# Two chained mixture-of-experts layers behind attention: earlier scores, tile indices read ahead, tile 2 gathered in place, expert 1's weights in quarters, the last hT in halves

**Profile.** How to read it: one execution, slowest core, us unless ns; L and a number is a source line. 1 busy time by engine, 2 the same in 40 slices (tenths; PEclk the granted TensorE clock), 3 DMA queues, 4 the chain that set the end, 5 groups by cost and what they waited for, 6 DMA issues and landing times.

```text
span 1385.8 us, 22244 instructions
## 1 busy us (share of the span) xinstructions
PE 1282.3 (93%) x7725; PEld 1008.6 (73%) x7725; DVE 979.1 (71%) x2369; ACT 464.5 (34%) x868; POOL 383.1 (28%) x326
## 2 busy tenths in 40 slices
PE   6999569899999999999998859899999999999996
PEld 5888447687888888888887337577777777777784
DVE  2677982776767776776678787878787878786521
ACT  2766752222222222222222042323242424242421
POOL 2244528646706170752000010111111111111110
PEclk9999889999999999999999979999999999999998
DMA  9999547893515152441110033141414141414100
GB/s 215 256 275 253 203 138 273 292 329 110 160 47 160 39 168 69 144 155 47 46 39 24 20 133 111 61 152 39 153 39 152 39 152 43 149 46 145 46 30 19
DMA packets 71016, 172.24 MB, mean 124 GB/s; under 512 B 11752, under 2 KB 30264, under 8 KB 70272
## 3 DMA queue, kind: packets, MB, share of 16 engines
q1 hardware_dynamic: 46576, 108.61, 25.7%
q0 software_dynamic: 12240, 40.02, 9.0%
q10 hardware_dynamic: 12096, 22.19, 4.9%
HBM read 129.42 MB, written 41.37 MB: 123 GB/s over the span
## 4 chain that ended last, share of the span: by engine, by line
PE 74%; DVE 11%; POOL 5%; DMA 5%; issue 3%; ACT 1%; SPq 0%; POOLq 0%; ACTq 0%; DVEq 0%
PE bank L788 52%; PE bank L860 5%; PE bank L806 4%; POOL w_lo L613 3%; PE kv_ps L708 2%; PE o_ps L750 2%; PE bank L926 2%; DMA xst<-x_rows,tok_i 2%; PE bank L853 1%; DMA q_sb<-in_q 1%; DMA x_sorted<-xst 1%; POOL w_hi L611 1%; POOL xst L643 1%; PE bank L843 1%; DMA w_sb<-in_moe_w 1%
## 5 line engine op out<-in xcount | busy, mean ns | idle before, releaser
L1449 DVE SCALAR_TENSOR_TENSOR bank<-bank,factor,wg2b 128x512 f32<-128x512 f32 x336 | 254.5, 758 | 10.4
L1415 DVE TENSOR_TENSOR hT_lo<-bank,hT_hi 128x512 fp32r<-128x512 f32 x150 | 96.5, 684 | 177.2 <-ACT hT_hi L1153 163.7
L1110 ACT ACTIVATE h<-bank 128x512 f32<-128x512 f32 x166 | 99.0, 599 | 296.6 <-PE bank L788 282.7
L788 PE MATMUL bank<-w_hi,xT_hi 128*128 (+1 forms) x600 | 174.3, 411 | 5.8 <-POOL w_lo L613 3.2
L672 POOL DMA_INDIRECT xg<-y_rows,gat_i x40 | 39.5, 987 | 482.7 <-DVE sca_i L1576 371.1
L788 PE MATMUL bank<-w_lo,xT_hi 128*128 (+1 forms) x600 | 171.7, 401 | 0.0
L788 PE MATMUL bank<-w_hi,xT_lo 128*128 (+1 forms) x600 | 167.5, 400 | 0.0
L788 PE MATMUL bank<-w_hi,hT_hi 128*128 (+1 forms) x600 | 161.3, 410 | 6.5 <-DVE score L1452 3.4
L788 PE MATMUL bank<-w_lo,hT_hi 128*128 (+1 forms) x600 | 159.4, 403 | 0.0
L788 PE MATMUL bank<-w_hi,hT_lo 128*128 (+1 forms) x600 | 155.5, 398 | 0.0
L613 POOL TENSOR_TENSOR w_lo<-w_sb,w_hi 128x1024 fp32r<-128x1024 f32 x56 | 134.3, 2399 | 4.5
(11 more groups left out here) (262 smaller groups left out, 1851.8 us busy)
## 6 DMA issues: line engine op xcount, KB each, us to landing
w_sb<-in_moe_w SPq DMA_DIRECT2D x112, 512.0 KB, 5.4
y_rows<-y ACTq DMA_DIRECT2D x43, 256.0 KB
x_sorted<-xst SPq DMA_DIRECT2D x41, 260.0 KB
xg<-x_sorted ACTq DMA_DIRECT2D x41, 260.0 KB
x_rows<-xrow POOLq DMA_DIRECT2D x24, 390.0 KB, 7.1
k_sb<-in_k SPq DMA_DIRECT2D x16, 576.0 KB, 18.8
v_sb<-in_v SPq DMA_DIRECT2D x16, 576.0 KB, 18.5
q_sb<-in_q SPq DMA_DIRECT2D x8, 1152.0 KB, 21.4
```

The lines of the kernel that those rows point to most:

```text
L788: mm = pe.matmul(ps, a[:, i % chunks, :], b[:, i % chunks, cols], start=(i == 0), stop=(i == 3 * chunks - 1))
L1110: act.activation(h[:, half * HALF:(half + 1) * HALF], h_ps[half][:, :], ACT.Copy if short else ACT.Relu).then_inc(s_h, 1)
L1415: dve.tensor_tensor(hT_lo[:, half * 4:(half + 1) * 4, :].rearrange("p a b -> p (a b)"), th_ps[half][:, :], hT_hi[:, half * 4:(half + 1) * ...
L1449: ch.link(dve.scalar_tensor_tensor(out=prod_ps[:, :], in0=y1_ps[t % 2][:, :], scalar=factor[:, t:t + 1], in1=wg2b[:, e, :], op0=ALU.mult, ...
```

**Starting point.**

| | us |
|---|---|
| median of 3 runs (lowest to highest) | 1388.57 (1383.29 to 1390.62) |
| the profiled execution, its own time | 1387.56 |
| its span | 1385.8 |
| TensorE matmul busy | 1282.3 (93%) |
| VectorE busy | 979.1 (71%) |
| ScalarE busy | 464.5 (34%) |
| GpSimd busy | 383.1 (28%) |

**Reference program.**

```python
def _attn_ref(q, k, v, g_norm):            # 8 batches, 8 heads, 576 rows, 64 wide
    kv = np.einsum('bhsd,bhse->bhde', k, v)
    out = np.einsum('bhsd,bhde->bhse', q, kv)
    rms = np.sqrt(np.mean(out * out, axis=-1, keepdims=True) + 1e-06)
    return (out / rms * g_norm)

def _moe_ref(x, w_gate, w_output_gate, w1, w2):   # N=4608, D=512, E=8, F=1024
    logits = x @ w_gate
    e_idx = np.argmax(logits, axis=1)
    ...
    for e in range(E):
        mask = e_idx == e
        h = np.maximum(x[mask] @ w1[e], 0.0)
        ye = h @ w2[e]
        out[mask] = gate_w[mask, None] * eom[mask, e, None] * ye

def _moe2_ref(x, w_gate, w1, w2):          # each expert takes N // E rows at most
    flat = (x @ w_gate).flatten()
    for idx in np.argsort(-flat):          # best score first, while the expert has room
        tok, e = (int(idx) // E, int(idx) % E)
        if assigned[tok] >= 0 or counts[e] >= cap:
            continue
        assigned[tok] = e
        counts[e] += 1
    for e in range(E):
        mask = assigned == e
        out[mask] = np.maximum(x[mask] @ w1[e], 0.0) @ w2[e]
```

**Patch.** It makes these changes. VectorE computes tile 0's scores behind tile 1 and not behind tile 2. TensorE reads the numbers that choose a tile's weight sets, and the count to wait for, one tile ahead. Tile 2 is gathered straight into `xgs[0]` once tile 0's low part is made, with no store and no load; the gathers go in the order 0, 1, 3, 2, 4. Expert 1's weights come in four transfers on semaphores of their own instead of two, and the first goes out ahead of any sorted store. The very last tile's `hT` is made and multiplied in halves, with nine matmuls on constants ahead of it.

```diff
--- before.py
+++ after.py
@@ -276,6 +276,7 @@
         s_xf = [sem(f"first_rows_gathered{i}") for i in range(2)]
         s_xl = [sem(f"sorted_rows_loaded{i}") for i in range(2)]
         s_pl = [sem(f"first_piece_loaded{i}") for i in range(2)]
+        s_p2 = [sem(f"second_weights_loaded{i}") for i in range(PIECES // 2)]
         s_clear = sem("staging_free")
         s_fhi = sem("first_weights_high")
         s_phi = sem("first_weights_high_pool")
@@ -487,8 +488,10 @@
             if not (isinstance(value, int) and value <= 0):
                 eng.wait_ge(s, value)
 
+        DIRECT = 3
+
         def rows_there(t):
-            return (s_xf[t], 16) if t < 2 else (s_xl[t % 2], t // 2 * 16)
+            return (s_xf[t % 2], t // 2 * 16 + 16) if t < DIRECT else (s_xl[t % 2], (t - DIRECT) // 2 * 16 + 16)
 
         @block.sync
         def _(sp):
@@ -514,8 +517,13 @@
                 sp.dma_start(w_sb[:, e, n * KC * F:(n + 1) * KC * F],
                              (w1, w2)[n][e].rearrange("(p c) f -> p (c f)", p=P)).then_inc(s, 16)
 
+            def load_second(i):
+                w, cols = (w1, w2)[i // 2][1], slice(i % 2 * 2 * w_piece, (i % 2 + 1) * 2 * w_piece)
+                sp.dma_start(w_sb[:, 1, i * 2 * w_piece:(i + 1) * 2 * w_piece],
+                             w.rearrange("(p c) f -> p (c f)", p=P)[:, cols]).then_inc(s_p2[i], 16)
+
             def store_sorted(t):
-                i, nth = t % STAGED, (t - 2) // STAGED + 1
+                i, nth = t % STAGED, (t - DIRECT) // STAGED + 1
                 sp.wait_ge(s_xs[i], nth * 16)
                 sp.dma_start(x_sorted[t * P:(t + 1) * P, :], xst[i][:, :]).then_inc(s_xo[i], 16)
 
@@ -536,19 +544,20 @@
             sp.wait_ge(s_fst, 16 * B)
             for i in range(2):
                 sp.wait_ge(s_xf[i], 16)
-            store_sorted(2)
-            load_half(1, 0, s_pl[0])
+            load_second(0)
             store_sorted(3)
+            load_second(1)
             sp.dma_start(wg2b[:, :, :], wg2_rows[:, :, :].to_broadcast([P, E, DM])).then_inc(s_wgb, 16)
             store_sorted(4)
-            load_half(1, 1, s_pl[1])
+            for i in range(2, PIECES // 2):
+                load_second(i)
             for t in range(5, T1):
                 store_sorted(t)
             for e in range(2, E):
                 end = sp.value_load(ends_i[0:1, e - 2:e - 1], min_val=1, max_val=T1 + 1)
                 sp.wait_ge(s_l2, end)
                 for i in range(PIECES):
-                    sp.wait_ge(s_pl[i % 2], ((e - 2) * (PIECES // 2) + i // 2 + 1) * 16)
+                    wait_pos(sp, s_pl[i % 2], ((e - 2) * (PIECES // 2) + i // 2) * 16)
                     load_piece(e % 2, i, w1[e], w2[e], s_pl[i % 2])
 
 
@@ -634,10 +643,12 @@
                 pool.wait_ge(s_xst[n], 16 * B)
 
             def gather_x(t):
-                if t < 2:
-                    dst, s = xgs[t][:, :], s_xf[t]
+                if t < DIRECT:
+                    dst, s = xgs[t % 2][:, :], s_xf[t % 2]
+                    if t >= 2:
+                        pool.wait_ge(s_xlo, t - 1)
                 else:
-                    i, before_t = t % STAGED, (t - 2) // STAGED
+                    i, before_t = t % STAGED, (t - DIRECT) // STAGED
                     dst, s = xst[i][:, :], s_xs[i]
                     wait_pos(pool, s_xo[i], before_t * 16)
                 pool.indirect_dma_start(out=dst, out_offset=None, in_=x_rows[:, :],
@@ -645,11 +656,11 @@
 
             pool.wait_ge(s_route, 1)
             pool.wait_ge(s_fst, 16 * B)
-            for t in range(5):
+            for t in (0, 1, 3, 2, 4):
                 gather_x(t)
             for i in range(PIECES):
-                if i % (PIECES // 2) == 0:
-                    pool.wait_ge(s_pl[i // (PIECES // 2)], 16)
+                if i % 2 == 0:
+                    pool.wait_ge(s_p2[i // 2], 16)
                 if i == 0:
                     pool.wait_ge(s_split, PIECES)
                 split_piece(1, i)
@@ -658,10 +669,10 @@
                 gather_x(t)
             for e in range(2, E):
                 for i in range(PIECES):
-                    pool.wait_ge(s_pl[i % 2], ((e - 2) * (PIECES // 2) + i // 2 + 2) * 16)
+                    pool.wait_ge(s_pl[i % 2], ((e - 2) * (PIECES // 2) + i // 2 + 1) * 16)
                     split_piece(e, i)
             for i in range(STAGED):
-                pool.wait_ge(s_xo[i], len(range(i, T1, STAGED)) * 16 - (16 if i < 2 else 0))
+                pool.wait_ge(s_xo[i], len(range(i, T1, STAGED)) * 16 - (16 if i < DIRECT else 0))
             pool.sem_inc(s_clear, 1)
 
 
@@ -752,9 +763,9 @@
                     mm.then_inc(s_o, 1)
 
 
-            def kept_running(times):
+            def kept_running(times, into=th_ps[1]):
                 for _ in range(times):
-                    pe.matmul(th_ps[1][:, :], ones_h[:, :], ones_h[:, :].unsqueeze(1).to_broadcast([P, 4, P]),
+                    pe.matmul(into[:, :], ones_h[:, :], ones_h[:, :].unsqueeze(1).to_broadcast([P, 4, P]),
                               start=True, stop=True)
 
             pe.wait_ge(s_tot, 1)
@@ -865,8 +876,10 @@
             pe.wait_ge(s_par, 1)
             pe.sem_inc(s_l2, 1)
 
-            def weights_of(t, both):
-                sets = [pe.value_load(tile_par[0:1, i, t:t + 1], min_val=0, max_val=1) for i in range(2)]
+            def sets_of(t):
+                return [pe.value_load(tile_par[0:1, i, t:t + 1], min_val=0, max_val=1) for i in range(2)]
+
+            def weights_of(sets, both):
                 return [w[:, i, :, :] for w, i in zip(both, sets)]
 
             def nothing(i):
@@ -874,13 +887,13 @@
 
             rows_in(0)
             kept_running(2)
+            sets = sets_of(0)
             for t in range(T1 + 1):
                 if t < T1:
-                    w = weights_of(t, w1_both)
+                    w = weights_of(sets, w1_both)
                     if t == 0:
                         pe.wait_ge(s_fhi, PIECES // 2)
                     else:
-                        need = pe.value_load(tile_wait[0:1, t:t + 1], min_val=PIECES, max_val=PIECES * E)
                         pe.wait_ge(s_split, need)
                     for half in range(2):
                         first_in_parts(t, w, half, (s_split, PIECES // 2) if t + half == 0 else None, nothing)
@@ -889,7 +902,11 @@
                 if t == 1:
                     pe.wait_ge(s_split, PIECES)
                 if t > 0:
-                    second_in_parts(t - 1, weights_of(t - 1, w2_both), None, None, nothing)
+                    second_in_parts(t - 1, weights_of(last_sets, w2_both), None, None, nothing)
+                last_sets = sets
+                if t + 1 < T1:
+                    sets = sets_of(t + 1)
+                    need = pe.value_load(tile_wait[0:1, t + 1:t + 2], min_val=PIECES, max_val=PIECES * E)
                 if t < T1:
                     h_turned(t)
 
@@ -1014,7 +1031,18 @@
             y_rows_in(0, 0, 0)
             for kk in range(E):
                 phase(kk // 2, kk % 2)
-            second_in_parts(NT2 + T1 - 1, [split_w[2 + i][1] for i in range(2)], None, None, lambda i: None, True)
+            kept_running(9, h_ps[0])
+            n, w = NT2 + T1 - 1, [split_w[2 + i][1] for i in range(2)]
+            pe.wait_ge(s_y, n)
+            for half in range(2):
+                pe.wait_ge(s_hT, n * 2 + half + 1)
+                pe.wait_ge(s_hlo, n * 2 + half + 1)
+                own = range(half * FC // 2, (half + 1) * FC // 2)
+                for rows, chunks in ((P, own[:1]), (LAST, own), (P, own[1:])):
+                    for c in chunks:
+                        mm = pe.matmul(y_ps[0:rows, :], hT_hi[:, c, 0:rows], w[rows < P][:, c, 0:DM],
+                                       start=(rows == P and c == 0), stop=(c == FC - 1 and rows == P))
+            mm.then_inc(s_l2, 1)
 
 
         @block.scalar
@@ -1119,7 +1147,7 @@
                 act.dma_start(y_rows[t * P:(t + 1) * P, :], ys[t % 2][:, :]).then_inc(s_yst[t % 2], 16)
 
             def sorted_in(t):
-                act.wait_ge(s_xo[t % STAGED], ((t - 2) // STAGED + 1) * 16)
+                act.wait_ge(s_xo[t % STAGED], ((t - DIRECT) // STAGED + 1) * 16)
                 act.wait_ge(s_xlo, t - 1)
                 act.dma_start(xgs[t % 2][:, :], x_sorted[t * P:(t + 1) * P, :]).then_inc(s_xl[t % 2], 16)
 
@@ -1193,8 +1221,6 @@
                     relu(t)
                 if t + 1 < T1:
                     rows_high(t + 1)
-                if t == 0:
-                    sorted_in(2)
                 if t + 3 < T1:
                     sorted_in(t + 3)
                 if t > 0:
@@ -1430,6 +1456,17 @@
                 dve.scalar_tensor_tensor(out=hT_hi[:, :, LAST:2 * LAST], in0=sumT, scalar=0.0, in1=hT_hi[:, :, 0:LAST].bitcast(F32),
                                          op0=ALU.max, op1=ALU.subtract).then_inc(s_hlo, 2)
 
+            def last_hT_short(n):
+                for half in range(2):
```

(13 more changed lines are left out.)

**Predicted.** TensorE was taken as saturated except for gaps, the deciding one its wait at expert 2, ending a GpSimd and DMA chain. 5.5 us there plus 2 us at the end, off 1388.57, gave 1381 us, range 1376 to 1386.

**After the run.** The edit hardly moved the run time (-0.34%).

| | before | after |
|---|---|---|
| median of 20 runs, us (lowest to highest) | 1387.64 (1381.87 to 1390.62) | 1381.72 (1380.12 to 1386.45) |
| ratio of the runs, 95% interval | | 0.9966 [0.9956, 0.9975] |
| span of the profiled execution, us | 1385.8 | 1379.1 |

The ratio is worth 4.7 us of 1387.64, the medians differ by 5.9.

A forecast was written before the change was run, and what follows sets the result against it.

The forecast's parts named there:

- Start of the chain: First layer, GpSimd's split of expert 1: its first load, a quarter of the set, lands near 203, 6 to 7 us sooner.
- 5.5 us from it at the third expert: First layer: expert 2's split comes 5.5 us sooner, some of the lead being lost to contention on busy DMA engines.
- TensorE's own stalls absorbed: First layer: TensorE's 3.0 us and 3.4 us waits go, but it then stands longer at expert 2, absorbing these gains.
- The restart after the wait stays slow: TensorE's resumption at expert 2 in the first layer: the 7.40 us restart stays.
- 2 us from the end: Last tile: with TensorE kept running and hT in halves, 2 us less.
- the total of 7.5 us: Whole kernel: 5.5 us at expert 2 plus 2 us at the end, less than 1388.57.

**Why the prediction held, and where its terms were off.**

The main cause of the measured gain is GpSimd's chain: the split of the second expert's weights, the gathers and sorted stores, and the load and split of the third expert's weights. TensorE resumes at the first layer's third expert when that chain ends. The change loads the second expert's weights in a first quarter ahead of every sorted store, and so starts the chain at 203.87 instead of 209.70 us; TensorE resumed at 326.86 and not 334.94. With the four transfers as the only change the kernel was already 0.23% faster (ratio 0.9977 [0.9965, 0.9989]); with two transfers put back into the changed kernel its gain fell to 0.12% (0.9988 [0.9976, 1.0001]).

- **Start of the chain, put near 203 us, 6 to 7 us sooner: right.** It started at 203.87. Counted from the routing, which itself moved by up to 2 us from run to run, it started after 20.2, 20.1 and 19.9 us in the three traces of kernels with two transfers behind tile 2's store, and after 12.9 us in the four of the changed kernel and its variants with the same transfers: 7.2 us sooner. Some 4 us of that come from not standing behind the store (16.1 us with tile 2 in place as the only change, 16.4 in the changed kernel with two transfers), the rest from the smaller first transfer. The transfer set the start no longer: in the changed kernel's trace VectorE's last split of the first expert ended at 203.74, and in all four GpSimd began some 0.14 us behind that split. So a still shorter transfer should win nothing more, which no run tried.
- **5.5 us from it at the third expert: too small in the traces.** TensorE resumed 8.1 us sooner in the two traces. Counted from the routing, the split of the third expert ended at 145.3, 142.4 and 145.0 us in the same three traces and at 135.8, 136.6, 138.5 and 136.3 in the same four: 7.4 us by the means. The prediction took 1 us or so off the lead for the busy DMA engines; the runs show that the lead of 7.2 us at the start was there in full at the end, though the ends scatter by 3 us between traces of the same order.
- **TensorE's own stalls absorbed: right in the changed kernel.** The wait at the third expert grew from 3.2 to 8.9 us. With the first tile's scores late again the kernel took 1380.83 us, and with 5.1 us of matmuls added 1382.46 us, against 1381.72: both free. The same matmuls were no longer free once the third expert's weights came early (5.1 us in the traces, 3 by the medians). The absorption has an end: with the four transfers alone and both stalls in place TensorE no longer waited at the third expert, and the split had been ready 3.4 us before it came.
- **The restart after the wait stays slow: right.** 24 matmuls took 7.53 us against 5.59 for the next 24. The granted clock fell to 0.50, the lower of its two levels, at 320.3 us, while TensorE waited, and was back at 1.00 from 330.6, 3.7 us after it resumed. The Trainium skill (TensorE: Matmul & The Clock Gate, Part 1) says that the throttled state is the default and that activity releases it; the trace agrees, with those 3.7 us of slow matmuls ahead of the rise.
- **2 us from the end: right for the last matmul, but it didn't show in the total.** The last matmul ended 2.3 us sooner after the last turning, from the halves and not from the matmuls on constants (without these it was 2.5). The step that failed is the sum: it carried this gain to the total and had no term for what the change does behind the last matmul. There the program's end grew from 10.5 to 12.8 us and took it all back. The new end is not to blame (with it as the only change the program's end stayed at 10.6). GpSimd's closing DRAIN went from 8.3 to 10.9 us, and what lengthened it is tile 2's gathering in place: 10.9 with that as the only change, 11.0 with it and the gathers in plain order, and 8.3 in all kernels without it.

So the total of 7.5 us had one term too small by about 2 and one of 2 that was cancelled. The time, 1381.72 us, lay in the range of 1376 to 1386 and within 1 us of the 1381 predicted, and that closeness is in part luck: the two errors offset each other, and the sum started from a median of 3 runs that lay 0.9 us above that of 20. The move was 0.34%: the likelier outcome had been put at over 0.5%, with 0.52, and it was the other, given 0.44.

The traces' terms (about 7.4 us) are more than the 4.7 us [3.5, 6.1] of the ratio. Three variants of the changed kernel that differed only in parts that were free gave 0.9958, 0.9964 and 0.9953. What makes up the last 2 us was not found: the traces are single executions, and the time from the first layer's last scores to the last turning, which the change doesn't touch, moved by up to 2.4 us between traces (605.2 to 607.6).

**What to carry to other kernels.**

When an engine waits for a side chain, look for the work in that chain that could run earlier, not for the engine's stalls ahead of it: loading and splitting the third expert's weights between the stores, as soon as their buffer was free, took the time from 1381.7 to 1371.6 us by the medians, where the whole change had won 6. A stall that is free now is not free once that wait is gone (gathering tile 2 in place: nothing clear of noise alone, 3 us by the medians with the third expert early). And read a gain at the end of the program from the end of the span, not from the last matmul.

**What the runs showed of the hardware.**

The DRAIN that closes GpSimd's stream took one of two lengths: 8.30 to 8.31 us in five kernels and 10.92 to 11.0 us in nine, one trace each, with 374 GpSimd instructions recorded in every one. The last scatter's transfer had landed 5.7 us before the end of the span in the kernel before and 8.3 us before it in the changed one, so the DRAIN did not end with it. What sets its length stayed open; only tile 2's gathering straight into its buffer (and with it one store and one load less) switches it, and the gathers' order doesn't. The Trainium skill (VectorE: DVE Perf Modes, The DRAIN you can't avoid) gives the DRAINs that the runtime puts ahead of and behind a program as about 12 ns on all engines. Of the DRAINs that close the streams here VectorE's, at 17 ns, is near that, and GpSimd's is not; the profile puts them down to a line of kernel.py, so they may be of another kind.

The 1.42 us without work ahead of the last tile left the granted clock at 1.00 in one trace. In the kernel before, 2.41 us without work were followed by a granted clock of 0.50 from 1370.4 to 1373.8 us, and there a half-width matmul started every 0.43 us, against every 0.23 at full clock.
